# Attention: transposes split into row halves, tiles rotating through three PSUM buffers

## What was changed

Every transpose of 128 rows becomes two of 64 rows, one for each half of the partitions; the halves write to two banks that serve for nothing else (`turned`). A tile's 576 keys lie in two banks as two pieces of 288, and the tiles go round through three buffers of two banks. The buffer that a step doesn't use for its tiles (`spare`) takes the shared block and the outputs. ScalarE copies all turned blocks of a step in one instruction behind both exponentials, and copies the shared block of the step just before (not of two before) ahead of them. The diff, cut to its core:

```diff
-OFF = HALF
-FB = 512 - OFF
-O0 = 512 + P
-B0 = O0 + 2 * (DH + 1)
+PC = SEQ // 2
+O0 = PC + HALF
 ...
-        def far_main(n):
-            return front[:, 2 * (n % 2), :]
-        def near(n):
-            return back[n % 2][:].rearrange("p a b -> p (a b)")
-        def whole(j, t):
-            if t == 1 or j % STEPS == FULL:
-                return near(j)[:, OFF:OFF + SEQ]
-            return fr[:, OFF:OFF + SEQ] if j % 2 == 0 else fr[:, 1024 - P:1024 - P + SEQ]
 ...
+        turned = front[:, 0:2, :]
+        def buffer(x):
+            return (front[:, 2:4, :], back[0][:], back[1][:])[x % 3]
+        def pieces_of(j, t):
+            return buffer(at(j)[2] + t)[:, :, 0:PC]
+        def fetched(j):
+            return buffer(at(j)[2] + 1)
+        def spare(j):
+            return buffer(at(j)[2] + 2)
+        def in_pieces(a):
+            return a.rearrange("p (c k) -> p c k", c=2)
+        def by_halves(a, n):
+            return a[:, :, 0:n * HALF].rearrange("p c (k m) -> p c k m", m=HALF)
 ...
+                if not (zero_h and j < 2):
+                    wait(pe, s_blk, n - 1)
                 if i == FULL:
                     q0, q1 = a[lo, 4 * P:SEQ], a[hi, 0:HALF]
-                    for to, k in ((slice(OFF, 512), slice(TAIL, TAIL + FB)), (slice(512, 512 + P), slice(TAIL + FB, KEYS))):
-                        pe.matmul(g[lo, to], q0, b[lo, k], start=True, stop=True)
-                        last = pe.matmul(g[hi, to], q1, b[hi, k], start=True, stop=True)
+                    g = pieces_of(j, 0)
+                    for c in range(2):
+                        if c == 1:
+                            wait(pe, s_ov, n - 2)
+                        k = slice(TAIL + c * PC, TAIL + (c + 1) * PC)
+                        pe.matmul(g[lo, c, :], q0, b[lo, k], start=True, stop=True)
+                        last = pe.matmul(g[hi, c, :], q1, b[hi, k], start=True, stop=True)
                     last.then_inc(s_scores, 1)
 ...
-                if j % 2 == 0:
-                    main, rest = (fr[:, OFF:512], b[lo, TAIL:TAIL + FB]), (fr[:, 512:512 + P], b[lo, TAIL + FB:KEYS])
-                    k0 = 0
-                else:
-                    main, rest = (fr[:, 1024:1024 + FB], b[lo, P:SEQ]), (fr[:, 1024 - P:1024], b[lo, 0:P])
-                    k0 = TAIL
-                pe.matmul(main[0], q0, main[1], start=True, stop=True)
+                f, g = pieces_of(j, 0), pieces_of(j, 1)
+                k0, k1 = (TAIL, 0) if j % 2 == 0 else (0, TAIL)
+                pe.matmul(f[:, 0, :], q0, b[lo, k0:k0 + PC], start=True, stop=True)
                 if zero_h and j == 0:
                     pe.wait_ge(s_td, 1)
-                pe.matmul(g[:, OFF:512], q1, b[hi, k0:k0 + FB], start=True, stop=True)
+                if i > 0:
+                    wait(pe, s_prob, done - 1)
+                pe.matmul(g[:, 0, :], q1, b[hi, k1:k1 + PC], start=True, stop=True)
+                if zero_h and j == 0:
+                    pe.wait_ge(s_qt, 1)
                 if zero_h and j == 1:
                     pe.wait_ge(s_raw[1], 64)
-                    prep(TURN, 1, KR).then_inc(s_tk, 1)
-                if i > 0:
-                    pe.wait_ge(s_prob, done - 1)
-                elif zero_h and bp == 0:
-                    pe.wait_ge(s_qt, 1)
-                pe.matmul(rest[0], q0, rest[1], start=True, stop=True).then_inc(s_scores, 1)
-                pe.matmul(g[:, 512:512 + P], q1, b[hi, k0 + FB:k0 + SEQ], start=True, stop=True).then_inc(s_scores, 1)
-            def turn_first(j, main):
-                first = own_blocks(j, 0)
+                    prep(front[:, 0, :], 1, KR).then_inc(s_tk, 1)
+                if not (zero_h and j < 3):
+                    wait(pe, s_ov, n - 2)
+                pe.matmul(f[:, 1, :], q0, b[lo, k0 + PC:k0 + SEQ], start=True, stop=True).then_inc(s_scores, 1)
+                pe.matmul(g[:, 1, :], q1, b[hi, k1 + PC:k1 + SEQ], start=True, stop=True).then_inc(s_scores, 1)
+            def turn_blocks(j, t):
+                first, to = own_blocks(j, t), own_turned(j, t)
                 for kb in range(4):
-                    last = pe.transpose(main[:, kb * P:(kb + 1) * P], pr[j % 2][:, (first + kb) * P:(first + kb + 1) * P], ident[:])
-                last.then_inc(s_ta, 1)
-            def turn_rest(j, to):
-                second = own_blocks(j, 1)
-                if tiles_in(j) == 2:
-                    for kb in range(4):
-                        last = pe.transpose(TURN[:, kb * P:(kb + 1) * P], pr[j % 2][:, (second + kb) * P:(second + kb + 1) * P], ident[:])
-                    last.then_inc(s_tb, 1)
-                pe.transpose(blk(to), pr[j % 2][:, 4 * P:5 * P], ident[:]).then_inc(s_tc, 1)
+                    for c in range(2):
+                        rs = half_of(c)
+                        last = pe.transpose(turned[:, c, (to + kb) * HALF:(to + kb + 1) * HALF],
+                                            pr[j % 2][rs, (first + kb) * P:(first + kb + 1) * P], ident[rs, rs])
+                return last
 ...
-                if i != FULL and not (zero_h and j < 2):
-                    pe.wait_ge(s_ea, n - 1)
                 if zero_h and j == 1:
                     pe.wait_ge(s_qd, 1)
                 scores(h, j, zero_h)
                 if zero_h and j == 0:
                     pe.wait_ge(s_q1, 32)
-                    prep(back[1][:, 0, :], 0, QR + 2, 2).then_inc(s_tq2, 1)
+                    prep(spare(0)[:, 0, :], 0, QR + 2, 2).then_inc(s_tq2, 1)
                 if i == FULL and not last_unit(last, bp):
-                    pe.wait_ge(s_raw[1 - bp], 64 * (h + 1))
-                    pe.wait_ge(s_ea, n - 1)
-                    prep(far_main(j), 1 - bp, QR).then_inc(s_tq, 1)
-                    pe.wait_ge(s_rt[1 - bp], 64 * (h + 1))
-                    pe.wait_ge(s_prob, done - 1)
-                    prep(front[:, 1, :], 1 - bp, TR, 1).then_inc(s_tt, 1)
+                    wait(pe, s_raw[1 - bp], 64 * (h + 1))
+                    wait(pe, s_prob, done - 1)
+                    prep_halves(fetched(j), 0, 1 - bp, QR, 4).then_inc(s_tq, 1)
+                    wait(pe, s_rt[1 - bp], 64 * (h + 1))
+                    prep_halves(fetched(j), 4 * HALF, 1 - bp, TR, 1).then_inc(s_tt, 1)
+                if not (zero_h and j < 2):
+                    wait(pe, s_ea, n - 1)
+                if i == 0 and not last_unit(last, bp) and not (zero_h and j == 0):
+                    wait(pe, s_raw[1 - bp], 64 * (h + 1))
+                    prep_halves(turned, 4 * HALF, 1 - bp, KR, 4).then_inc(s_tk, 1)
+                if i == 1 and not last_unit(last, bp):
+                    wait(pe, s_kd, u + 2)
                 if not (zero_h and j < 1):
-                    pe.wait_ge(s_prob, done if i == 0 else done - 1)
-                    turn_first((j - 1) % US, far_main(j + 1))
                     if i != 0:
-                        pe.wait_ge(s_prob, done)
-                    if i != 0 and not (zero_h and j < 2):
-                        if i == 1:
-                            if not last_unit(last, bp):
-                                pe.wait_ge(s_kd, u + 2)
-                        else:
-                            pe.wait_ge(s_eb, 8 * h + 4 * bp + i - 1)
-                    elif zero_h and j == 1:
-                        pe.wait_ge(s_kd, 2)
-                    turn_rest((j - 1) % US, near(j + 1))
-                if i == 0 and not last_unit(last, bp) and not (zero_h and j == 0):
-                    pe.wait_ge(s_raw[1 - bp], 64 * (h + 1))
-                    pe.wait_ge(s_eb, 8 * h + 4 * bp)
-                    prep(TURN, 1 - bp, KR).then_inc(s_tk, 1)
+                        wait(pe, s_prob, done - 1)
+                        turn_blocks((j - 1) % US, 0)
+                    wait(pe, s_prob, done)
+                    turn_shared((j - 1) % US, spare(j))
+                    turn_blocks((j - 1) % US, 0 if i == 0 else 1).then_inc(s_ta, 1)
                 if not (zero_h and j < 2):
                     if (j - 2) % STEPS == 0:
                         pe.wait_ge(s_v[(j - 2) // STEPS], 96 * (h + 1))
-                    if (j - 2) % STEPS != FULL:
-                        h2, j2 = (h, j - 2) if j >= 2 else (h - 1, j - 2 + US)
-                        pe.wait_ge(s_eb, 8 * h2 + 4 * (j2 // STEPS) + j2 % STEPS + 1)
-                    pe.wait_ge(s_blk, n - 1)
-                    values((j - 2) % US, near(j + 1)).then_inc(s_val, 1)
+                    wait(pe, s_blk, n)
+                    values((j - 2) % US, spare(j)).then_inc(s_val, 1)
 ...
             def pair_blocks(j, src):
-                act.copy(pt[j % 2][:, 4, :], blk(src)).then_inc(s_blk, 1)
+                act.copy(pt[j % 2][:, 8, :].rearrange("p (c m) -> p c m", c=2), blk(src)).then_inc(s_blk, 1)
 ...
-            def evacuate(j, t, src):
-                kb = own_blocks(j, t)
-                return act.copy(pt[j % 2][:, kb:kb + 4, :], src.rearrange("p (k m) -> p k m", k=4))
```

(106 more changed lines are left out.)

32 lines of the change are left out of this document (17 added, 15 removed).

## The computation

```python
# q, k, v: (4, 8, 576, 64), float32; tau = 0.02
scores = scale * np.matmul(q, k.transpose(0, 1, 3, 2))
thresh = np.max(scores, axis=-1, keepdims=True) - tau
scores = np.where(scores >= thresh, scores, -1000000000.0)
scores = scores - np.max(scores, axis=-1, keepdims=True)
attn = np.exp(scores)
attn = attn / (np.sum(attn, axis=-1, keepdims=True) + 1e-09)
x = np.matmul(attn, v)          # to (2304, 512)
x = _moe_ref(x, ...)            # top 1 of 8 experts, 512 -> 1024 -> 512
return _moe2_ref(x, ...)        # 4 experts, weighted by given probabilities
```

## The kernel as it stood

| | |
|---|---|
| median of 3 runs | 1388.25 us (1388.0 to 1389.5) |
| span of the profiled execution | 1385.9 us |
| TensorE matmul busy | 1370.5 us (99%), 10237 instructions |
| VectorE busy | 990.5 us (71%) |
| ScalarE busy | 672.3 us (49%) |
| granted TensorE clock | 9 tenths or more in all 40 slices |

### Its profile

The page is one execution under the profiler, slowest core; times in us unless marked ns, Lnnn a source line. Parts: engine busy times, 40 slices in busy tenths (PEclk is TensorE's granted clock), DMA queues, the critical chain, the costliest instruction groups (busy, mean ns, idle before and its releaser), DMA issues.

```text
span 1385.9 us, 27943 instructions
## 1 busy us (share of the span) xinstructions
PE 1370.5 (99%) x10237; PEld 1202.5 (87%) x10237; DVE 990.5 (71%) x1498; ACT 672.3 (49%) x1164; POOL 181.5 (13%) x330
## 2 busy tenths in 40 slices
PE   8999999998999999999999999999999999999999
PEld 6777777777888888899898989989898989989897
DVE  7888888865877777798766757784766687584762
ACT  6777777764666666664333324442332444142330
POOL 3222222213222222251000000200000020000000
PEclk9999999999999999999999999999999999999999
DMA  4332323214988889943121212311130322111111
GB/s 95 68 69 57 68 61 70 54 27 146 340 289 278 282 291 308 349 134 117 52 106 36 101 61 77 137 61 67 56 106 34 119 81 87 61 62 63 58 61 46
DMA packets 170309, 160.67 MB, mean 116 GB/s; under 512 B 89824, under 2 KB 122944, under 8 KB 170240
## 3 DMA queue, kind: packets, MB, share of 16 engines
q1 hardware_dynamic: 163216, 140.65, 32.2%
q0 software_dynamic: 5824, 18.83, 3.7%
q10 hardware_dynamic: 1200, 0.26, 0.1%
HBM read 143.58 MB, written 16.12 MB: 115 GB/s over the span
## 4 chain that ended last, share of the span: by engine, by line
PE 95%; DVE 2%; issue 1%; ACT 1%; DMA 0%; POOL 0%; ACTq 0%; DVEq 0%; POOLq 0%
PE front L1258 6%; PE front L1257 6%; PE front L1256 6%; PE back L845 6%; PE back L1186 6%; PE back L1188 6%; PE back L1187 6%; PE front L870 4%; PE front L1128 3%; PE front L1127 3%; PE front L1126 3%; PE back L1257 3%; PE back L1258 3%; PE back L1256 3%; PE front L888 2%; PE front L1186 2%
## 5 line engine op out<-in xcount | busy, mean ns | idle before, releaser
L1186 PE MATMUL back<-x2h,w1h 128*128 128x384 f32 x480 | 160.7, 335 | 0.2 <-DVE two L1998 0.2
L1188 PE MATMUL back<-x2h,w1l 128*128 128x384 f32 x480 | 160.5, 334 | 0.0
L1187 PE MATMUL back<-x2l,w1h 128*128 128x384 f32 x480 | 160.4, 334 | 0.0
L1258 PE MATMUL front<-dn_h,h2l 128*128 128x512 f32 x368 | 143.6, 390 | 0.0
L1257 PE MATMUL front<-dn_l,h2h 128*128 128x512 f32 x368 | 143.4, 390 | 0.0
L1256 PE MATMUL front<-dn_h,h2h 128*128 128x512 f32 x368 | 143.3, 390 | 0.0
L1552 ACT COPY one<-front 128x384 f32<-128x384 f32 x48 | 22.6, 470 | 206.8 <-PE front L1188 189.0
L800 POOL DMA_INDIRECT out<-rows,out_i x15 | 20.0, 1332 | 698.2 <-DVE rows L1990 696.4
L845 PEld LDWEIGHTS back<-vv,pt 128*64 128x64 f32 x2840 | 89.3, 137 | 13.1 <-issue 13.1
L845 PE MATMUL back<-vv,pt 128*64 128x65 f32 x2840 | 100.2, 224 | 0.0
L1873 DVE TENSOR_TENSOR w1l<-w1r,w1h 128x1024 fp32r<-128x1024 f32 x84 | 97.5, 1217 | 0.0
(11 more groups left out here) (310 smaller groups left out, 3659.7 us busy)
## 6 DMA issues: line engine op xcount, KB each, us to landing
early<-in_moe_w SPq DMA_DIRECT2D x64, 512.0 KB
ring<-in_moe_w SPq DMA_DIRECT2D x64, 512.0 KB
w1r<-in_moe_w SPq DMA_DIRECT2D x48, 512.0 KB, 3.6
dn_r<-in_moe_w SPq DMA_DIRECT2D x48, 512.0 KB, 6.1
tokens_x<-x_nat SPq DMA_DIRECT2D x16, 288.0 KB, 4.4
vv<-in_v SPq DMA_DIRECT2D x32, 128.0 KB, 2.3
raw<-in_k SPq DMA_DIRECT2D x30, 128.0 KB, 2.7
raw<-in_q SPq DMA_DIRECT2D x30, 128.0 KB, 2.5
```

Source lines behind the costliest of these rows:

```text
L1186: pe.matmul(to[:, 0:CH], w1h[:, w, kk, fs], x2h[:, x, kk, :], start=start and kk == 0, stop=False, skip_group_check=not start)
L1187: pe.matmul(to[:, 0:CH], w1h[:, w, kk, fs], x2l[:, x, kk, :], start=False, stop=False, skip_group_check=not start)
L1188: last = pe.matmul(to[:, 0:CH], w1l[:, w, kk, fs], x2h[:, x, kk, :], start=False, stop=kk == 1, skip_group_check=not start)
L1258: last = pe.matmul(to, h2l[:, f, ts], w2_block(dn_h, f), start=False, stop=n == KF - 1)
```

## A guess before measuring

TensorE, the limit before, was to yield to chains of waits through VectorE's product and the shared-block copy: 3.4 to 3.55 us a two-tile step against 3.63 us, about 0.15 us in each of 80 steps, 12 us less: 1376 us, between 1360 and 1392.

## On the chip

Run time stayed within half a per cent, up by 0.39%.

| | before | after |
|---|---|---|
| median, us | 1388.88 (1388.0 to 1390.86, 6 runs) | 1394.98 (1392.41 to 1395.98, 6 runs) |
| span of the profiled execution, us | 1385.9 | 1393.0 |
| TensorE matmul busy, us | 1370.5 | 1364.4 |
| mean of a unit in the steady part, us | 18.34 | 18.58 |

The ratio is 1.0039, with a 95% interval of 1.0028 to 1.0051. The new kernel is 0.4% slower, where 12 us less were forecast. A unit is taken from the start of one FULL step to that of the next on TensorE; in the new kernel units of 18.46 and 18.72 us alternate.

A forecast was written before the change was run, and what follows sets the result against it.

The forecast's parts named there:

- second chain: Attention steps: products, transposes, shared-block copy, values (1.39 us) and the next products were to take about 3.4 us a step.
- the step of 3.4 to 3.55 us: Two-tile step of the attention: forecast at this length against 3.63 us, about 0.15 us less in each of 80 steps.
- TensorE set the pace before: Attention stage of the kernel before: TensorE, busy 98.65 of 100 us, was taken to set the pace.
- VectorE's gap of 0.30 us: Before VectorE's second product: the 0.30 us gap was to go, as the copy no longer stands between the exponentials.
- The saving of the transposes: TensorE: paired 64-row transposes, 0.045 us less for each of 50 blocks, 2.2 us a unit, 35 us if TensorE stayed limit.
- The chain through the product: Second tile's scores wait for VectorE's product of the predecessor's first tile, whose buffer they reuse: 3.3 to 3.75 us a step.
- The way to the other side: First tile's second piece queues behind the waiting product: 3.8 us a step, kernel near 1394 us; chance of slower 0.22.

## Looking back

### Why the prediction was wrong

The forecast was 12 us less; the kernel became 6.1 us slower (1394.98 against 1388.88 us). In what follows a step is one round of scores, transposes and values, a unit is five of them, and there are 80 in all; the large copy is ScalarE's one copy of the turned blocks, and the shared block is the one that belongs to both tiles of a step, with a copy of its own.

The two sides of the sum are parted by one run. With 128-row transposes in the new buffers and order the kernel took 1416.35 us: the 64-row transposes gave 21.4 us there, and buffers and order cost 27.7 us against the kernel before.

**The main cause** is that the values wait for the copy of the shared block. The new kernel transposes that block into the buffer into which the values of the same step are written, and the values wait until ScalarE has copied it out, though they multiply with an older block. TensorE stands idle meanwhile, 0.20 us ahead of most steps' values (48 times, 9.6 us in 200 us), and its busy time in the attention fell from 98.65 to 93.71 us in 100. With the shared block transposed first, right behind the scores, so that its copy runs under the other transposes, the kernel took 1376.93 us: 18.1 us less, and 17.45 us a unit instead of 18.58 us. That is as much as lies between forecast and result. A small part of it is that these transposes then no longer wait for the large copy; no run parts the two.

**The step that failed** is the "second chain, products, transposes, shared-block copy, values and the next products, about 3.4 us", and the step of 3.4 to 3.55 us drawn from it. The steps measured 3.72 us in the mean (18.58/5), more than the 3.67 us of before (18.34/5), and 3.75 us from values to values in the step shown. The sum had been added up from old durations and left out two things. One is the wait of the values for the shared block's copy, as above. The other is that the scores take longer: from their start to the transposes a unit needs 7.06 us instead of 5.81 us, 20 us over 16 units. In one step shown it is 1.45 instead of 1.18 us, since the two tiles' pieces start 0.25 us apart and no longer 0.01 us. There nine blocks start in 0.39 us less, and 0.27 us of it is lost ahead of the transposes and 0.24 us behind them: the step is 0.12 us longer from scores to values.

**That TensorE set the pace before** was right. Moving the turned blocks' copy behind both exponentials in the old kernel took away VectorE's gap of 0.30 us, to which the forecast gave a value, and cost 21.6 us, for TensorE's scores waited.

**The saving of the transposes** was forecast at 0.045 us for each of 50 blocks, 2.2 us a unit. The mechanism was right, for two 64-row transposes do run together, and the size nearly so where the blocks start: four in 0.27 us, and 0.44 us for four of 128 rows, 0.04 us a block. Of that only 0.030 us a block and 1.49 us a unit reached the time, because shorter transposes no longer cover the copy of the shared block: with 128-row ones the values' wait for it isn't among the waits of TensorE's matmuls.

**The chain through the product** was forecast as the other limit: the second tile's scores wait for VectorE's product of the tile before, 3.3 to 3.75 us a step. The wait is there. It is what holds the second tile's pieces back, by 0.25 us in one step and by 0.84 us in the third step of a unit, and so it bears on the longer stretch of the scores. What it costs stays open, for no run takes it away alone: with both pieces of the first tile ahead of it in every step the new kernel took 6.7 us more (1401.66 us), as the pieces of the two tiles then no longer run in pairs. With the shared block already first, doing so in the third step alone changed nothing (1376.20 against 1374.81 us).

**The way to the other side** named nearly the measured time, 1394 us, and that was luck. Its mechanism, a first tile whose second piece is stuck behind the held-back one, shows in the third step of a unit only (0.15 us behind it, 0.99 us after the first piece); in the step before it that piece starts 0.34 us behind, when its own tile's first piece is through. And its step of 3.8 us, 0.17 us more than 3.63 us, makes 1402 us over 80 steps and not 1394 us.

**What no term had** is the start. In the first profile of the new kernel TensorE runs at half its clock from about 11 to 20 us, and 4.4 us are lost by the first FULL step (the last step of the first unit), more than half of the 7.1 us between the two profiles. With transposes put into the idle stretch there it took 1390.86 us, and in a second group 1390.76 against 1394.04 us. What exactly brings the clock down stays open: an idle stretch of 0.65 us at the same place in the old kernel, against 0.82 us in the new one, did nothing (1388.65 us).

### What to carry to other kernels

When a buffer scheme is redone, ask of each buffer who must have left it before the bottleneck may write into it, and in which step. Here data and outputs shared a buffer before and after, but the reader came a step later before and within the step after; the wait was no longer for data but for room, and at 0.23 us in each of 80 steps (18.1 us) it outweighed most of what a cheaper instruction brought (21.4 us). Put the small piece that must go to another engine first, and let the bottleneck's own long work cover its way; the shorter that work becomes, the less it covers. And an operation made cheaper by itself should be priced by a version that has everything else of the new layout; here that one run parted 21 us of gain from 28 us of cost.

### What the runs showed of the hardware

- Two 64-row transposes of different partition halves run together: four blocks in 0.27 us, where four 128-row ones take 0.44 us from start to start.
- A gap of 0.39 to 0.44 us of "issue" at the weight load behind the scores is not idle time of TensorE. Three idle 128-row transposes put there (0.32 us) cost 34 us in 78 steps, 0.44 us a step: not hidden, and with a new gap of 0.17 us between them and the 64-row transposes that follow.
- One and the same kernel starts in more than one way, and this makes two times of it: with idle transposes at the start nine runs lie within 1.2 us (1390.3 to 1391.5) and two lie 6 us above. In an execution that starts slow the clock column still reads 1.00, while passes of 288 columns are 0.61 us apart instead of 0.32 us.
